# An attention, expert and gated-product kernel: its opening in three PSUM banks on three engines, its last output units by token tile, its expert sums per quarter

### Which function is being tuned?

```python
# attention: q, k, v are (2, 8, 768, 64), proj is (64, 6)
q_bits = (np.einsum('bhsd,dk->bhsk', q, proj) > 0).astype(np.int64)
k_bits = (np.einsum('bhsd,dk->bhsk', k, proj) > 0).astype(np.int64)
mask = (q_bits * powers).sum(-1)[:, :, :, None] == (k_bits * powers).sum(-1)[:, :, None, :]
scores = np.where(mask, scale * np.matmul(q, k.transpose(0, 1, 3, 2)), -1000000000.0)
attn = np.exp(scores - np.max(scores, axis=-1, keepdims=True))
x = np.matmul(attn / (np.sum(attn, axis=-1, keepdims=True) + 1e-09), v)   # -> (1536, 512)
# experts: w1 is (8, 512, 1024), w2 is (8, 1024, 512)
e_idx = np.argmax(x @ w_gate, axis=1)
for e in range(8):
    mask = e_idx == e
    out[mask] = gate_w[mask, None] * eom[mask, e, None] * (np.maximum(x[mask] @ w1[e], 0.0) @ w2[e])
# gated product: w_a and w_b are (512, 1536), w_out is (1536, 512)
return ((x @ w_a) * (x @ w_b)) @ w_out
```

### What does the change do?

Head 0's preparation no longer uses the functions of the other heads. q and k are issued first, ScalarE makes their high parts and VectorE the low ones; the twelve transposes go to three banks, and ScalarE and VectorE copy them out together. q and k are moved to the other partitions as soon as they are copied, ahead of the gate weights, and the four early weight chunks are issued after head 1's work in the queue instead of ahead of the moves. The projections of both halves stand in two banks, and VectorE writes k's bits where they belong, so that two moves of head 0 fall away. The clearing of KA goes from VectorE to GpSimd, that of LG too, and GpSimd splits the first two early chunks after head 1 and not within heads 0 and 1. In the experts TensorE signals each quarter of an expert's last output unit, and the reading out starts at the first; it stands ahead of the chunk's split in ScalarE's and VectorE's order. The last product unit is made in two halves, and the last two output units run tile by tile, with a signal for each finished tile.

```diff
@@ sync
-            sp.dma_start(PJ[0:D, :], proj).then_inc(cst, 16)
-            sp.dma_start(PJ[D:P, :], proj).then_inc(cst, 16)
             for g in range(2):
                 sp.dma_start(qraw[g], q_v[:, g]).then_inc(q_in[g], 16)
                 sp.dma_start(kraw[g], k_v[:, g]).then_inc(k_in[g], 16)
+                if g == 0:
+                    sp.dma_start(PJ[0:D, :], proj).then_inc(cst, 16)
+                    sp.dma_start(PJ[D:P, :], proj).then_inc(cst, 16)
                 sp.dma_start(vraw[g], v_v[:, g]).then_inc(v_in[g], 16)
...
-            for c in range(EARLY):
-                load(c)
...
-            move_rows(0, 0)
+            sp.wait_ge(prepped, 2)
+            sp.wait_ge(first_copied, 2)
+            sp.dma_start(QA[0][0:D, :].bitcast(f32), QB[0][0:D, :].bitcast(f32)).then_inc(qk_ready[0], 16)
+            sp.dma_start(KA[0][0:D, :].bitcast(f32), KB[0][D:P, :].bitcast(f32)).then_inc(qk_ready[0], 16)
+
+            sp.wait_ge(consts, 6)
...
             for u in range(2):
                 head(u, u)
                 move_rows(u + 1, 1 - u)
+            for c in range(EARLY):
+                load(c)
@@ gpsimd
+            pool.wait_ge(consts, 3)
+            for u in range(2):
+                pool.memset(KA[u][D + 32:P, :].bitcast(f32), 0.0).then_inc(ka_zero, 1)
+                pool.wait_ge(ka_zero, u + 1)
...
-            split_qk(0, 0, True)
...
             for u in range(2):
                 head(u, u)
-                split_early(u)
+            for c in range(2):
+                split_early(c)
@@ scalar
-            for n in range(3):
-                copy_qk(0, 0, n)
+            for raw, s, dst, n in ((qraw, q_in, Q2, 0), (kraw, k_in, K2, 1)):
+                act.wait_ge(s[0], 16)
+                act.activation(dst[0][:, :, n, :], raw[0], ACT.Copy).then_inc(first_hi, 1)
+            act.wait_ge(prep_ps, 1)
+            act.activation(QB[0][:, 0:512], PRB[:, 0:512], ACT.Copy, scale=SCALE).then_inc(prepped, 1)
+            act.wait_ge(prep_ps, 3)
+            act.activation(KB[0][:, 256:768], SP[0][:, 1, :], ACT.Copy).then_inc(prepped, 1)
...
             def copy_y(e):
 
-                act.wait_ge(y_ps, (e + 1) * KF)
                 for m in range(4):
+                    if m < 3:
+                        act.wait_ge(y_part, 3 * e + m + 1)
+                    else:
+                        act.wait_ge(y_ps, (e + 1) * KF)
...
+                if u % KF == 1 and u > KF:
+                    copy_y(u // KF - 1)
+                if u < UNITS:
                     if 1 <= u <= 5:
...
-                if u % KF == 1 and u > KF:
-                    copy_y(u // KF - 1)
...
-                act.wait_ge(g_done, v + 1)
                 need(act, o_ps, v - 1)
-                act.activation(GS[v % 2][0], gS[v % 2], ACT.Copy).then_inc(g_hi, 1)
+                for n, cols in enumerate(product_parts(v)):
+                    act.wait_ge(g_done, v + n + 1)
+                    act.activation(GS[v % 2][0][:, cols], gS[v % 2][:, cols], ACT.Copy).then_inc(g_hi, 1)
@@ vector
+            for raw, dst, n in ((qraw, Q2, 0), (kraw, K2, 1)):
+                dve.wait_ge(first_hi, n + 1)
+                dve.tensor_tensor(dst[0][:, :, 1 - n, :], raw[0], dst[0][:, :, n, :].bitcast(f32), ALU.subtract).then_inc(first_split, 1)
...
+            dve.wait_ge(prep_ps, 2)
+            dve.tensor_scalar(QB[0][:, 512:768], SP[0][:, 0, 0:256], SCALE, None, ALU.mult).then_inc(first_copied, 1)
+            dve.tensor_copy(KB[0][:, 0:256], SP[0][:, 0, 256:512]).then_inc(first_copied, 1)
...
-            for n in range(2):
-                bits_of(0, 0, n)
+            for n, bank in enumerate((OT, PRB)):
+                dve.wait_ge(z_ps, n + 1)
+                cols = slice(n * HALF, (n + 1) * HALF)
+                for dst, src, done in ((QA[0][D:P, cols], slice(D, P), bits_done), (KA[0][D:D + 32, cols], slice(D + 32, P), first_k_bits)):
+                    dve.tensor_scalar(dst, bank[src, 0:HALF], above[src, :], worth[src, :], ALU.is_gt, ALU.mult).then_inc(done, 1)
@@ tensor
+            def first_head():
+
+                pe.wait_ge(setup, 2)
+                for n, bank in enumerate((PRB, SP[0][:, 0, :], SP[0][:, 1, :])):
+                    pe.wait_ge(first_split, 1)
+                    for c in range(4):
+                        if 4 * n + c == NQ:
+                            pe.wait_ge(first_split, 2)
+                        last = transposed(4 * n + c, 0, bank[:, c * P:(c + 1) * P])
+                    last.then_inc(prep_ps, 1)
+                pe.wait_ge(setup, 6)
+                for ready, parts in (((prepped, 1), (0, 1)), ((prepped, 2), (2, 3))):
+                    pe.wait_ge(*ready)
+                    pe.wait_ge(first_copied, 2)
+                    for n, bank in enumerate((OT, PRB)):
+                        for i in parts:
+                            z, x = PROJ[i]
+                            last = pe.matmul(bank[:, 0:HALF], z, x[0][:, n * HALF:(n + 1) * HALF], start=i == 0, stop=i == 3)
+                        if i == 3:
+                            last.then_inc(z_ps, 1)
...
-            for v in range(SLOTS + 1):
+            def out_tile(w, t):
+
+                wo = [x[:, w % 2 * 512:w % 2 * 512 + 512] for x in ring(NCE + 3 * (w // 2) + 2)]
+                last = product(BANK[t], block_of(GS[w % 2], t * P), wo, w % NF == 0, w % NF == NF - 1)
+                return last.then_inc(o_tile, 1) if w % NF == NF - 1 and (t < 3 or w == SLOTS - 1) else last
+
+            for v in range(SLOTS):
                 slot(v)
+
+            wait_split(pe, NCH - 1)
+            for w, t in ((SLOTS - 2, 0), (SLOTS - 2, 1), (SLOTS - 2, 2), (SLOTS - 1, 0), (SLOTS - 1, 1),
+                         (SLOTS - 2, 3), (SLOTS - 1, 2), (SLOTS - 1, 3)):
+                pe.wait_ge(g_lo, w + 1 + (t // 2 if w == SLOTS - 1 else 0))
+                out_tile(w, t)
```

More of the change, by code:

```diff
@@ L208, in lsh_attention_moe_kernel @@
         bit_rows = sem("bit_row_constants")
-        k0_split = sem("first_k_split")
+        first_hi = sem("first_qk_high_parts")
+        first_split = sem("first_qk_split")
         lg_zero = sem("logits_cleared")
@@ L219, in lsh_attention_moe_kernel @@
         ka_zero = sem("spare_k_rows_cleared")
+        first_copied = sem("first_qk_copied")
+        first_k_bits = sem("first_k_bits")
         qk_hi = sem("qk_high_parts")
@@ L303, in lsh_attention_moe_kernel @@
         y_ps = sem("expert_output_unit")
+        y_part = sem("expert_output_part")
         y_low = sem("y_low_half_copied")
@@ L327, in lsh_attention_moe_kernel @@
         o_ps = sem("out_unit")
+        o_tile = sem("out_tile_finished")
         o_scaled = sem("out_scaled")
@@ L363, in slot_chunks, with product_parts @@
             return [] if j >= SLOTS // 2 else [NCE + 3 * j, NCE + 3 * j + 1] if v % 2 == 0 else [NCE + 3 * j + 2]
+        def product_parts(v):
+            return (slice(0, 512),) if v < SLOTS - 1 else (slice(0, 256), slice(256, 512))
         def extra_windows(eng, window):
@@ L438, in move_rows @@
                                  QA[u][D + 32:P, n * HALF:(n + 1) * HALF].bitcast(f32)).then_inc(qk_ready[u], 16)
-            move_rows(0, 0)
+            sp.wait_ge(prepped, 2)
[3 more added lines that the diff above has]
+            sp.wait_ge(consts, 6)
+            rh = RH.rearrange("p (h c) -> p h c", h=H)
+            with nc.allow_non_contiguous_dma(reason="small gate weights"):
+                for r in range(2):
+                    sp.dma_start(rh[r * D:(r + 1) * D, :, D:D + E], w_gate.rearrange("(h d) e -> d h e", h=H)).then_inc(gates_in, 16)
+                    sp.dma_start(rh[r * D:(r + 1) * D, :, D + E:FW], w_ogate.rearrange("(h d) e -> d h e", h=H)).then_inc(gates_in, 16)
             for u in range(2):
@@ L480, in _, with split_qk @@
                                pattern=[[-1, P]], channel_multiplier=1).then_inc(consts, 1)
-            def split_qk(h, u, first=False):
-                for raw, s, dst, n in ((qraw, q_in, Q2, 2 * h), (kraw, k_in, K2, 2 * h + 1)):
[L485 to L490, removed]
+            pool.wait_ge(consts, 3)
+            for u in range(2):
+                pool.memset(KA[u][D + 32:P, :].bitcast(f32), 0.0).then_inc(ka_zero, 1)
+                pool.wait_ge(ka_zero, u + 1)
+            def split_qk(h, u):
+                for raw, s, dst, n in ((qraw, q_in, Q2, 2 * h), (kraw, k_in, K2, 2 * h + 1)):
                     pool.wait_ge(s[u], 16 * ((h >> 1) + 1))
@@ L551, in head @@
                     store_x(h - 1, 1)
+            pool.wait_ge(first_split, 2)
+            for n in range(2):
+                pool.engine_nop().then_inc(qk_hi, 1)
+                pool.engine_nop().then_inc(qk_split, 1)
             split_qk(1, 1)
+            pool.memset(LG.rearrange("p a b -> p (a b)"), 0.0).then_inc(lg_zero, 1)
             pool.wait_ge(lg_zero, 1)
@@ L788, in _ @@
```

(68 more changed lines are left out.)

### Where does the old version spend its time?

One profiled execution on the slowest core, in us unless ns is written; L12 is line 12 of the kernel. 1 busy time (PEld: TensorE's weight loads), 2 busy tenths in 40 slices (PEclk: granted clock), 3 DMA queues, 4 the chain that ended last, 5 costly groups with the idle time before them and its releaser, 6 DMA issues.

```text
span 825.8 us, 13504 instructions
## 1 busy us (share of the span) xinstructions
PE 761.9 (92%) x4518; PEld 676.1 (82%) x4518; DVE 513.8 (62%) x1017; ACT 417.7 (51%) x720; POOL 171.8 (21%) x224
## 2 busy tenths in 40 slices
PE   2599999999999985899999998899999999999994
PEld 1498889898889874889999998788888888888883
DVE  2498888888888977667766665433345342544222
ACT  1477777777777762455665554332333333432210
POOL 6435344353354253500000000000001000010001
PEclk9999999999999997799999999899999999999997
DMA  4432222222222212846655664323224322342001
GB/s 114 122 86 72 69 77 67 70 80 71 71 76 64 66 63 67 292 166 200 204 186 198 204 190 147 103 77 128 77 102 133 123 88 91 99 157 76 1 1 51
DMA packets 66292, 89.36 MB, mean 108 GB/s; under 512 B 6848, under 2 KB 48832, under 8 KB 66240
## 3 DMA queue, kind: packets, MB, share of 16 engines
q1 hardware_dynamic: 62784, 79.25, 31.3%
q0 software_dynamic: 3456, 9.44, 3.5%
HBM read 74.52 MB, written 6.29 MB: 98 GB/s over the span
## 4 chain that ended last, share of the span: by engine, by line
PE 77%; DVE 10%; ACT 4%; issue 4%; DMA 1%; SPq 1%; POOL 1%; DVEq 0%; POOLq 0%; ACTq 0%
PE PTP L1175 34%; PE SP L1175 12%; PE SP L1195 6%; PE OT L1118 6%; PE PTP L1132 6%; PE SP L1090 5%; DVE FR L819 3%; PE SP L1196 3%; PE PRB L1062 2%; DVE AR L840 2%; ACT FR L634 2%; PE OT L1103 2%; PE PRB L1073 2%; DVE FR L803 1%; ACT FR L655 1%
## 5 line engine op out<-in xcount | busy, mean ns | idle before, releaser
L1175 PE MATMUL PTP<-FR 128*128 128x512 f32 (+1 forms) x1632 | 303.2, 339 | 8.8 <-DVE FR L860 8.8
L860 DVE TENSOR_TENSOR FR<-AR,FR 128x1024 fp32r<-128x1024 f32 (+3 forms) x195 | 180.6, 950 | 185.1 <-ACT FR L655 155.8
L1175 PEld LDWEIGHTS PTP<-FR 128*128 128x128 f32 x1632 | 257.1, 193 | 44.9 <-issue 8.4
L655 ACT ACTIVATE FR<-AR 128x1024 fp32r<-128x1024 f32 x114 | 118.1, 1051 | 1.8 <-POOL AR L532 1.8
L819 DVE TENSOR_TENSOR FR<-PTP,FR 128x384 fp32r<-128x384 f32 x192 | 97.9, 552 | 20.0 <-ACT FR L634 17.2
L634 ACT ACTIVATE FR<-PTP 128x768 fp32r<-128x768 f32 x96 | 78.0, 813 | 61.7 <-PE PTP L1132 61.7
L605 POOL DMA_INDIRECT out_dram<-AR x12 | 11.8, 985 | 465.3 <-DVE AR L1019 463.5
L1175 PE MATMUL SP<-FR 128*128 128x512 f32 x432 | 103.6, 389 | 0.0
L625 ACT ACTIVATE AR<-SP,AR 128x768 f32<-128x768 f32 x96 | 95.7, 997 | 8.1 <-DVE AR L813 8.1
L840 DVE TENSOR_REDUCE AR<-SP 128x1 f32<-128x768 f32 x96 | 91.0, 948 | 14.1 <-PE SP L1090 14.1
L1090 PE MATMUL SP<-FR 128*128 128x384 f32 x384 | 85.1, 343 | 11.9 <-DMA FR<-FR 11.8
(11 more groups left out here) (97 smaller groups left out, 706.0 us busy)
## 6 DMA issues: line engine op xcount, KB each, us to landing
AR<-in_moe_w_dram SPq DMA_DIRECT2D x64, 512.0 KB, 3.5
AR<-in_moe_w_a_dram SPq DMA_DIRECT2D x18, 512.0 KB, 3.4
AR<-in_moe_w_b_dram SPq DMA_DIRECT2D x18, 512.0 KB, 3.5
AR<-in_moe_w_out_dram SPq DMA_DIRECT2D x18, 512.0 KB, 4.3
FR<-FR SPq DMA_DIRECT2D x32, 192.0 KB, 2.5
AR<-in_q_dram SPq DMA_DIRECT2D x16, 192.0 KB, 2.4
AR<-in_k_dram SPq DMA_DIRECT2D x16, 192.0 KB, 2.4
AR<-in_v_dram SPq DMA_DIRECT2D x16, 192.0 KB, 2.3
```

The source lines that it names most:

```text
L655: act.activation(ring(c)[0], RAW[c % NRAW], ACT.Copy).then_inc(chunk_hi, 1)
L860: return dve.tensor_tensor(out, a, b, op)
L1175: ins = pe.matmul(ps, l, r, start=first and m == 0, stop=last and m == 2)
```

### How long did it take before?

| | |
|---|---|
| median of 3 runs | 827.11 us (826.66 to 827.55) |
| profiled execution | 827.44 us, its span 825.8 us |
| TensorE matmul busy | 761.9 us (92% of the span) |
| VectorE, ScalarE, GpSimd busy | 62%, 51%, 21% |
| mean granted TensorE clock, 0 to 152 us | 1.00 |
| 152 to 352 us | 0.95 |
| 430 to 620 us | 0.98 |
| TensorE busy, 0 to 27.3 us | 5.54 us |
| TensorE busy, 620 to 800 us | 180.0 us |
| GpSimd busy, 52 to 77 us | 15.01 us |

### What happened to the run time?

Faster: a run takes 2.6% less time than it did.

| | before | after |
|---|---|---|
| median | 827.33 us (826.66 to 828.10, 4 runs) | 805.36 us (804.66 to 807.08, 4 runs) |
| span of the profiled execution | 825.8 us | 805.4 us |
| first score of head 0 starts at | 27.28 us | 12.24 us |
| TensorE matmul busy | 761.9 us (92%) | 759.3 us (94%) |

The time falls by 22.0 us, to a ratio of 0.9737 (95% interval 0.9719 to 0.9755). The predicted time was 806.5 us. The profiled execution of after was the slowest of its four (807.08 us), so the spans, on which the rest of this text is built, differ by 20.4 us only. The work is the same: TensorE is busy for 2.6 us less. What shrinks is the time in which it stands still.

A forecast was written before the change was run, and what follows sets the result against it. TensorE, 92% busy, was taken to bound the kernel almost everywhere, so only its standstills could give time. Terms of 14.4 + 2.3 + 1.1 + 2.9 = 20.7 us led to 806.4 us; predicted 806.5 us, range 801 to 812 us.

The forecast's parts named there:

- the start of the first score: Opening, head 0: first score starts at 12.9 us instead of 27.28, a gain of 14.4 us.
- Every term of the opening: Head 0's preparation: transposes end at 7.2 us, moves leave at 7.8 and land near 11.5, bit operations end near 12.8.
- GpSimd should hold nobody: Head 2: late chunk splits cost GpSimd some 9 us, where 10 of 25 us are free, and delay no one.
- The expert boundaries: Between experts: TensorE waits 2.3 us for the sums, and all of it should go.
- The 1.1 us ahead of the gated product: Before the gated product: the 4.8 us wait holds four quarters' reading out; three done early give an estimated 1.1 us.
- The end: After the last matmul: tiles 0 and 1 ready earlier move the last scatter forward two to three 1.27 us periods, 2.9 us.
- The clock: From 152 to 352 us it ran at 0.95, costing 10 us; its place may shift and take back some gain.
- three more such dips: Strongest way to a slower kernel: a denser start brings three clock dips of 10 us each, ending at 836 us; slower 0.02.

### Why was the prediction right, and where it was not?

**The main cause is the start of the first score.** It moves from 27.28 to 12.24 us, 15.0 of the 20.4 us by which the profiled spans differ; with the opening's and attention's part of the change alone the span fell by 14.6 us (the median by 16.4). I had forecast a start at 12.9 us, 14.4 us sooner. The larger half of it is the order of one queue: with nothing changed but head 0's moves issued ahead of gate weights and chunks, the first score started at 18.09 us (9.2 us sooner) and the kernel took 817.8 us. With the 2 MB of chunks ahead of the moves again in the kernel after, it started at 18.78 and took 811.9 us. The moves themselves are quick: the last one landed 1.84 us after the bits were done once nothing large was ahead of it, against 7.26 us behind the chunks, and it left 3.8 us sooner. The remaining 5.8 us are the earlier load of q and the work on three banks and engines (TensorE's first transpose starts at 4.71 instead of 6.95 us, and the bits are done 7.4 us later instead of 9.25), and 1.8 us for the last move, which no longer follows the bits.

**Every term of the opening was somewhat too long, and none was wrong in kind.** The transposes ended at 6.45 us instead of the 7.2 that I counted, and the moves left at 7.10 instead of 7.8; the bits, the last thing waited for, were done at 12.10 instead of 12.8. Of the parts of this path the writing of k's bits in place earned almost nothing: with the two moves of k's bits put back the first score came at 12.47 us, 0.23 us later, as two operations of 0.7 us replace a move that lands in 1.9 us.

**"GpSimd should hold nobody" failed.** I had said that the two chunk splits that now run in head 2 fit into GpSimd's free time and hold no one. They fitted, but they held VectorE. Its addition on 128x3 elements, 0.16 us at most other places, took 1.84 us, until a GpSimd copy of 128x1024 elements that had begun 0.08 us earlier was over, and TensorE waited 1.22 us behind it. Attention gave back 1.7 us, 1.4 of them there. With the second split moved to the end of attention the addition took 0.21 us, and the expert stage started 1.33 us sooner. The Trainium skill, "SBUF — State Buffer", section "SBUF: two separate sides", has the rule: VectorE and GpSimd share a pair of ports that is locked for a whole instruction, by a GpSimd operation or by one of VectorE's that works in a two-port mode, and whoever comes second waits. The trace agrees: in four kernels in which the two overlap there, the addition began 0.08 to 0.66 us behind GpSimd's operation and ended 0.02 to 0.03 us after it. Not every VectorE operation is held: in after one on 128x1 elements took its usual 0.15 us at 49.99, inside a GpSimd operation that ran from 49.27 to 51.65.

**The expert boundaries were mis-sized.** I took 2.3 us of TensorE's waits, read from a view that began at 390 us and so held only five of the seven boundaries. All seven had 3.2 us of idle time, and the traces give more than that: in after the distance between two of ScalarE's units across a boundary is 2.60 us like any other, where it was 3.27 us. One boundary in TensorE's timeline shows why, first in before, then in after (start, duration, engine, line):

```profile
365.86 1.50 PE L1175 MATMUL PTP<-FR 128*128 128x224 f32 x12
367.81 0.44 PE L1195 MATMUL SP<-FR 128*128 128x448 f32 x1 [0.45 <-DVE AR L860]
```

```profile
352.12 1.50 PE L1231 MATMUL PTP<-FR 128*128 128x224 f32 x12
353.46 0.38 PE L1251 MATMUL SP<-FR 128*128 128x448 f32 x1
```

Without the wait the output matmul starts 1.34 us after the start of the group ahead of it, 0.16 us before that group's end; with the wait it starts 1.95 us after. So a boundary with 0.45 us of idle time costs 0.6 to 0.7 us, as the overlap is lost too. From the third expert unit to the last the three kernels with the old expert code take 167.9 us and four of the five with the new one 163.0 (the fifth 163.3): 4.9 us. The other 0.4 of the stage's 5.3 us came from where the clock rose among the first two units.

**The 1.1 us ahead of the gated product did not come.** I had put the wait of 4.8 us down to the reading out of four quarters, so that three done early would shorten it. The sums of the last expert do end sooner behind TensorE's last output (0.92 us instead of 1.82), but TensorE's wait is 5.8 us and not 4.8, because by the traces the sums are not what the gated product's first operand comes last from. Its path has two steps, in before (TensorE's last output ends at 513.48):

```profile
516.73 2.17 ACT L746 ACTIVATE FR<-AR 128x512 fp32r<-128x512 f32 x4
517.44 1.29 DVE L860 TENSOR_TENSOR FR<-AR,FR 128x512 fp32r<-128x512 f32 x2 [2.15 <-ACT FR L746]
```

and in after (it ends at 494.84):

```profile
498.12 2.17 ACT L772 ACTIVATE FR<-AR 128x512 fp32r<-128x512 f32 x4
499.79 2.50 DVE L889 TENSOR_TENSOR FR<-AR,FR 128x512 fp32r<-128x512 f32 x4 [4.03 <-ACT FR L772]
```

ScalarE's first high part starts 3.2 to 3.4 us behind TensorE's last output in all eight kernels, whether the sums end 0.9 or 1.8 us behind it. So the early sums gained nothing. VectorE's first low part starts 0.7 us behind the high part in before, 1.7 in after and 2.8 with the opening's part alone; that is what makes the wait longer. The wait is 4.7 to 4.8 us in the three kernels with the old opening and 5.0 to 6.8 in the five with the new one, and with the experts' part alone it is 4.7 us, so the signals per quarter did not lengthen it. Why the new opening should do so, with the same code at that place, no run shows. ScalarE's idle time ahead of its step (2.0 us in before, 2.8 in after) is put down to no other engine, and with the longer waits VectorE starts well after the first of the high parts (0.54 us each) is done.

**The end came as forecast:** 2.9 us predicted, from output tiles that are ready before the last matmul. The last scatter starts 2.24 us behind the last matmul instead of 4.96, a gain of 2.7 us: the first scatter now starts 1.59 us ahead of the last matmul's end instead of 1.13 behind it, and the four still run one behind another.

**The clock was read too roughly, without harm.** I called the mean of 0.95 between 152 and 352 us a loss of 10 us that might move, and named as the way to a slower kernel that a denser start brings three more such dips. The view of windows shows what it is (stretch, its length, busy time and count of TensorE, its weight loads, VectorE, ScalarE and GpSimd, then granted clock, DMA share and GB/s). In the kernel before:

```profile
310.00:350.00 40.00, 28.22 (x181) 26.23 (x181) 27.32 (x82) 13.90 (x25) 18.07 (x17) 0.74 0.53 177
510.00:540.00 30.00, 25.19 (x107) 20.79 (x106) 11.30 (x17) 11.23 (x20) 0.00 (x0) 0.89 0.23 73
```

and the same stages of the kernel after:

```profile
296.00:336.00 40.00, 27.96 (x180) 25.99 (x181) 27.71 (x83) 13.85 (x25) 17.68 (x17) 0.74 0.53 177
492.00:522.00 30.00, 24.21 (x101) 19.93 (x100) 10.47 (x16) 10.93 (x19) 0.00 (x0) 0.89 0.23 73
```

A mean of 0.74 is some 20 us at 1.2 GHz and the rest at 2.4 GHz. TensorE was busy for 13.2 of these 20.5 us in before and for 12.4 in after. As an estimate, full speed would have halved that and so saved at most 6.6 or 6.2 us, not 10. Both dips lie where TensorE has just been kept waiting, by the routing and by the way into the gated product, and both are equally long in the two kernels. They moved with the stages, and what they cost differs by little: the 0.4 us at the start of the experts is their part of the gain. The three new dips did not come in after. With the opening's part alone the granted clock was 0.61 from 12 to 16 us, and head 0 was not slower for it (VectorE scaled its first group 21.6 us behind the first score, in after 22.7).

So the total, 806.5 us against 805.4 measured, is in part luck: it is closer than its terms. By the landmarks, 1.7 us that attention gave back, 1.0 us lost ahead of the gated product, 1.1 us of gain that failed there and 0.2 us less at the end stand against 0.6 us more in the opening and 3.0 us more in the experts. That gives 20.3 us where I had 20.7; the 22.0 us between the medians are more, as the profiled execution of after was the slowest of its four.

### What carries over to other kernels?

- When the first piece of work waits for a DMA, look in the chain of waits at what the queue issues ahead of it, both for waits in its program and for bytes. Bulk loads that nobody needs for a long time belong behind the small moves that everybody waits for, and putting them there may be worth more than all rework of the engines (here 9.2 against 5.8 us).
- A GpSimd operation of 2 us is not free because GpSimd has room: it can hold a tiny VectorE operation on the critical path until it ends. Put long ones where VectorE has no such operation due, or cut them.
- Size a boundary by the distance of the same instruction on both sides of it, over all its occurrences, and not by the idle time in one window (here 4.9 us against 2.3).
- Before counting on an earlier signal, look whether the next stage's first operand waits for that signal. Here the last expert's sums ended 0.9 us sooner and moved nothing.

### What did the runs show of the hardware?

- VectorE's copy of the identity (128x128) took 0.85 us in the five kernels where GpSimd clears 32x768 elements at that time, and 0.23 in the three others. In after the first of the two clearings, half of 1.52 us, ends near 2.5 us and the copy at 2.59, which looks like the hold described above. But by the trace the copy began at 1.74 and the clearing at 1.77, so the one that was held came first; no run isolated it.
- A move of 48 KB between partitions landed in a median of 1.9 us of its issue over the kernel, and in 7.26 us behind 2 MB of weights.
- The wait of TensorE between the experts and the gated product varied between 4.7 and 6.8 us over eight kernels. Three of them have the same code there and differ only in what runs long before: 4.8, 4.8 and 6.8 us. No run told why.
